# Attention, gated layer and max layer on one core: packed rows turned in another bank, passage reordered, row work moved between engines

### What does this kernel compute?

```python
def _attn_ref(q, k, v, p):                 # q, k, v: (8, 8, 576, 64), p: (8, 8, 32, 64)
    scale = 1.0 / np.sqrt(q.shape[-1])
    def sm_attn(qq, kk, vv):
        s = scale * np.matmul(qq, kk.transpose(0, 1, 3, 2))
        s = s - np.max(s, axis=-1, keepdims=True)
        a = np.exp(s)
        a = a / (np.sum(a, axis=-1, keepdims=True) + 1e-09)
        return np.matmul(a, vv)
    p_packed = sm_attn(p, k, v)
    return sm_attn(q, p_packed, p_packed)

def _moe_ref(x, w_in, w_out, g_ln):        # x: (4608, 512), w_in: (512, 1024)
    h = x @ w_in
    e = np.exp(h - np.max(h, axis=-1, keepdims=True))
    sm = e / (np.sum(e, axis=-1, keepdims=True) + 1e-09)
    solu = h * sm
    mu = np.mean(solu, axis=-1, keepdims=True)
    var = np.mean((solu - mu) ** 2, axis=-1, keepdims=True)
    ln = (solu - mu) / np.sqrt(var + 1e-06) * g_ln
    return ln @ w_out

def _moe2_ref(x, w1, w2, w3, w_out):       # w1, w2, w3: (512, 768), w_out: (768, 512)
    return np.maximum(np.maximum(x @ w1, x @ w2), x @ w3) @ w_out
```

### Which lines change?

1. The turned packed rows get their own place: columns 256 to 511 of the second scores' second bank (bank 3), or of bank 5 for the last batch. They leave the rotation of the two turn banks, and VectorE's part of their copy signals `packedT_first`.
2. The turned a1 is produced, copied and consumed with its last block first, and `pack` waits for each of the three copied parts instead of for all.
3. In the step before the last, `merge` comes before the turned q on TensorE, and ScalarE's order of copies is changed to match.
4. The low part of the second weights of batches 0 and 1 (`lo_a`) is formed in the middle of the next step rather than at a step's end; the single rows centred in the middle steps move a few places forward.
5. The last two rows of w_out are scaled by ScalarE (`scale_w_out`) and freed of their mean by GpSimd (`centre_scaled`), no longer by one VectorE operation for each row.
6. The epsilon of the two attention softmaxes stands in memory beside each sum and is added by a `tensor_reduce` over the pair, no longer by a `tensor_scalar`.

```diff
--- before.py
+++ after.py
@@ -141,11 +141,11 @@
     spare_base = cursor[0]
     m1 = place("m1", [P, QUADS])
     nb1 = place("nb1", [P, QUADS])
-    sum1 = place("sum1", [P, QUADS])
+    sum1 = place("sum1", [P, QUADS, 2])
     sum1_eps = place("sum1_eps", [P, QUADS])
     inv1 = place("inv1", [P, QUADS])
     m2 = place("m2", [P, QUADS, S // NPACK])
-    sum2 = place("sum2", [P, QUADS, S // NPACK])
+    sum2 = place("sum2", [P, QUADS, S // NPACK, 2])
     sum2_eps = place("sum2_eps", [P, QUADS, S // NPACK])
     inv2 = place("inv2", [P, QUADS, S // NPACK])
     pT = place("pT", [P, QUADS, P])
@@ -230,8 +230,9 @@
     v_loaded, q_loaded, p_loaded = sem("v_loaded"), sem("q_loaded"), sem("p_loaded")
     turn_copied = [sem(f"turn_copied{i}") for i in range(2)]
     kT_filled, pT_filled, qT_filled, packedT_filled = sem("kT_filled"), sem("pT_filled"), sem("qT_filled"), sem("packedT_filled")
-    packedT_second = sem("packedT_second")
+    packedT_first, packedT_second = sem("packedT_first"), sem("packedT_second")
     s1_filled, m1_ready, nb1_ready, s1_exp = sem("s1_filled"), sem("m1_ready"), sem("nb1_ready"), sem("s1_exp")
+    eps_ready = sem("eps_ready")
     inv1_step, inv1_ready = sem("inv1_step"), sem("inv1_ready")
     a1T_filled, a1T_copied = sem("a1T_filled"), sem("a1T_copied")
     u_filled = sem("u_filled")
@@ -253,6 +254,7 @@
     weight_hi, weight_split = sem("weight_hi"), sem("weight_split")
     w_out_loaded, gain_ready, share_ready = sem("w_out_loaded"), sem("gain_ready"), sem("share_ready")
     column_filled, mean_filled = sem("column_filled"), sem("mean_filled")
+    w_out_scaled = sem("w_out_scaled")
     centred, w_out_hi, w_out_split = sem("centred"), sem("w_out_hi"), sem("w_out_split")
     h_filled, h_max, h_neg, h_exp, h_used = sem("h_filled"), sem("h_max"), sem("h_neg"), sem("h_exp"), sem("h_used")
     bn_step, inv_step, moments_ready = sem("bn_step"), sem("inv_step"), sem("moments_ready")
@@ -357,7 +359,7 @@
                 names += [("mean",)]
             names += [("k", b + 2, j) for j in range(2, QH + 1)] + [("p", b + 2)]
         if b + 1 >= 0:
-            names += [("q", b + 1, 0), ("q", b + 1, 1), ("packed", b + 1)]
+            names += [("q", b + 1, 0), ("q", b + 1, 1)]
             names += [("q", b + 1, j) for j in range(2, QH + 1)]
         if b == MEAN_STEP:
             names += [("column",)]
@@ -370,6 +372,13 @@
     def turn_before(*name):
 
         return turn_at[name] // 2
+
+    A1_ORDER = (J - 1, *range(J - 1))
+    A1_STARTS = {J - 1: 0, 0: 1, 4: 2}
+
+    def packed_area(b):
+
+        return ps[:, wide_banks[0] + 1 if b == B - 1 else mid_banks[1], QUADS * P:2 * QUADS * P]
 
     def turn_done(*name):
 
@@ -650,6 +659,14 @@
             def w_out_pair(n):
                 c = 2 * n
                 return [w[:, c:c + 2, :] for w in w_out_s] + [weight_raw[n % 2][:, :].rearrange("p (k n) -> p k n", k=2)]
+
+            def centre_scaled(n):
+
+                pool.wait_ge(w_out_scaled, 2)
+                pool.wait_ge(*turn_done("mean"))
+                raw = weight_raw[n % 2][:, :].rearrange("p (k n) -> p k n", k=2)
+                mean = column_mean[:, :].unsqueeze(1).broadcast_to([P, 2, DM])
+                pool.tensor_tensor(raw, raw, mean, ALU.subtract).then_inc(centred, 2)
 
             def hi_w_out(n):
 
@@ -743,6 +760,7 @@
 
             for g in range(QUADS):
                 sub2(B - 1, g)
+            centre_scaled(K1 // 2 - 1)
             hi_w_out(K1 // 2 - 1)
             lo_w_out(K1 // 2 - 1)
             for g in range(QUADS):
@@ -865,7 +883,7 @@
             def turn_a1(b):
 
                 pe.wait_ge(s1_exp, QUADS * b + QUADS)
-                for m in range(J):
+                for m in A1_ORDER:
                     bank = ps[:, a1T_banks[m // 4], :]
                     last = pe.transpose(bank[:, m % 4 * P:(m % 4 + 1) * P], a1[:, m, :, :], ident[:, :])
                     if m % 4 == 3 or m == J - 1:
@@ -878,26 +896,29 @@
                     if b == B - 1:
 
                         pe.wait_ge(h_used, 1)
-                if turn_at["q", b, n] == turn_at["packed", b] + 2:
-
-                    pe.wait_ge(packedT_second, b + 1)
                 turn_rows(bank, q_raw, Q_ORDER[n]).then_inc(qT_filled, 1)
 
             def pack(b):
 
                 pe.wait_ge(v_loaded, 16 * b + 16)
-                pe.wait_ge(a1T_copied, 3 * b + 3)
-                for m in range(J):
+                for m in A1_ORDER:
+                    if m in A1_STARTS:
+
+                        pe.wait_ge(a1T_copied, 3 * b + A1_STARTS[m] + 1)
                     for x in range(2):
                         rows = slice(x * 2 * NPACK, (x + 1) * 2 * NPACK)
                         for g in range(QUADS):
                             last = pe.matmul(ps[rows, u_banks[g], 0:2 * D], a1T[half(g), m, rows],
-                                             v_raw[half(g), 2 * x:2 * x + 2, token_of(m), :], start=m == 0, stop=m == J - 1)
+                                             v_raw[half(g), 2 * x:2 * x + 2, token_of(m), :], start=m == J - 1, stop=m == J - 2)
                 last.then_inc(u_filled, 1)
 
             def turn_packed(b):
-                bank = take_bank("packed", b)
-
+                bank = packed_area(b)
+
+                if b == B - 1:
+                    pe.wait_ge(m_copied[0], b)
+                elif b > 0:
+                    pe.wait_ge(s2_turned, QUADS * b)
                 pe.wait_ge(packed_first, b + 1)
                 pe.wait_ge(packed_second, b + 1)
                 for g in range(QUADS):
@@ -906,7 +927,7 @@
 
             def scores2(b, g):
 
-                pe.wait_ge(*turn_done("packed", b))
+                pe.wait_ge(packedT_first, b + 1)
                 pe.wait_ge(packedT_second, b + 1)
                 pe.wait_ge(*turn_done("q", b, QH - 1))
                 pe.wait_ge(*turn_done("q", b, QH))
@@ -1027,14 +1048,13 @@
                     pack(b + 1)
                 if third and not first:
                     up(0, 1)
+                    merge(b)
                 if second:
                     turn_q(b + 1, 0)
-                if second:
                     turn_q(b + 1, 1)
                     turn_packed(b + 1)
-                if second:
                     turn_q(b + 1, 2)
-                if third:
+                if third and first:
                     merge(b)
                 if second:
                     turn_q(b + 1, 3)
@@ -1275,11 +1295,11 @@
 
                 act.wait_ge(nb1_ready, QUADS * b + g + 1)
                 act.activation(a1[:, :, g, :], scores1_bank(g).rearrange("r (j p) -> r j p", j=J), ACT.Exp,
-                               bias=nb1[:, g:g + 1], scale=SCALE, accum_out=sum1[:, g:g + 1]).then_inc(s1_exp, 1)
+                               bias=nb1[:, g:g + 1], scale=SCALE, accum_out=sum1[:, g, 0:1]).then_inc(s1_exp, 1)
 
             def copy_a1(b, part):
 
-                act.wait_ge(a1T_filled, 3 * b + part + 1)
+                act.wait_ge(a1T_filled, 3 * b + (part + 1) % 3 + 1)
                 n = 4 if part < 2 else 1
                 copy(a1T[:, 4 * part:4 * part + n, :], ps[:, a1T_banks[part], 0:n * P].rearrange("r (j c) -> r j c", j=n))\
                     .then_inc(a1T_copied, 1)
@@ -1293,7 +1313,7 @@
             def copy_packedT(b):
 
                 act.wait_ge(packedT_filled, b + 1)
-                src = turned("packed", b)[:, 0:QUADS * P].rearrange("c (y l n) -> c l y n", l=2, n=NPACK)
+                src = packed_area(b).rearrange("c (y l n) -> c l y n", l=2, n=NPACK)
                 dst = packedT[b % 2][:, :, :].rearrange("c (y l) n -> c l y n", l=2)
                 for jj in range(2):
                     last = copy(dst[half(jj), 1], src[half(1), 1])
@@ -1316,6 +1336,15 @@
                 dst = merged_of(b)[:, g, :]
                 bank = wide_banks[g]
                 copy(dst.rearrange("r (n c) -> r n c", n=WIDE), ps[:, bank:bank + WIDE, :]).then_inc(m_copied[g], 1)
+
+            def scale_w_out(n):
+
+                act.wait_ge(w_out_loaded, 16)
+                act.wait_ge(gain_loaded, 16)
+                act.wait_ge(w_out_split, n - 1)
+                for c in (2 * n, 2 * n + 1):
+                    act.activation(weight_raw[n % 2][:, c % 2 * DM:(c % 2 + 1) * DM], w_out_raw[:, c, :], ACT.Copy,
+                                   scale=gain[:, c:c + 1]).then_inc(w_out_scaled, 1)
 
             def take_packed(b):
 
@@ -1340,7 +1369,7 @@
                     copy_k(b + 2, 2)
                     copy_k(b + 2, 3)
                 if second:
-                    for part in range(3):
+                    for part in (2, 0, 1):
                         copy_a1(b + 1, part)
                 if third and not first:
                     exp_h(0, 0)
@@ -1351,20 +1380,30 @@
                     copy_p(b + 2)
                 if second:
                     take_packed(b + 1)
+                if third and not first:
+                    exp2(b, 1)
+                    copy_m(b, 0)
```

(59 more changed lines are left out.)

### What did one profiled run look like?

How to read it: one execution, slowest core, us unless ns; L and a number is a source line. 1 busy time by engine, 2 the same in 40 slices (tenths; PEclk the granted TensorE clock), 3 DMA queues, 4 the chain that set the end, 5 groups by cost and what they waited for, 6 DMA issues and landing times.

```text
span 1020.5 us, 14952 instructions
## 1 busy us (share of the span) xinstructions
PE 993.5 (97%) x6026; PEld 796.6 (78%) x6026; DVE 594.0 (58%) x960; ACT 356.0 (35%) x583; POOL 269.4 (26%) x228
## 2 busy tenths in 40 slices
PE   6989999999999999999999999999999999999998
PEld 5656567887887887878888888888888888888887
DVE  1788899765865767564655726664365736553121
ACT  5867753333442442333212422224122332122111
POOL 0368753439949992700000000000000000000000
PEclk9999999999999999999999999999999999999999
DMA  8979827226564582235745345453544535432341
GB/s 296 390 259 307 295 102 258 106 103 250 216 224 182 193 317 83 103 113 187 295 161 203 134 176 192 174 212 114 196 175 185 179 131 214 163 140 93 117 161 42
DMA packets 49764, 189.85 MB, mean 186 GB/s; under 512 B 9888, under 2 KB 9888, under 8 KB 39328
## 3 DMA queue, kind: packets, MB, share of 16 engines
q1 hardware_dynamic: 43472, 153.89, 42.4%
q0 software_dynamic: 6224, 35.00, 9.1%
HBM read 141.30 MB, written 47.58 MB: 185 GB/s over the span
## 4 chain that ended last, share of the span: by engine, by line
PE 84%; DVE 8%; ACT 4%; issue 3%; DMA 1%; POOL 0%; SPq 0%; ACTq 0%
PE ps L1171 28%; PE ps L783 27%; PE ps L1203 14%; PE ps L1194 5%; PE ps L1073 3%; PE ps L894 2%; DVE h_lo L1574 1%; PE ps L990 1%; DVE spot L1889 1%; PE ps L797 1%; DVE spot L1880 1%; DMA p_raw<-in_p_dram 1%; PE ps L799 1%; DVE a2T L1662 1%; ACT qT L1248 1%
## 5 line engine op out<-in xcount | busy, mean ns | idle before, releaser
L1171 PE MATMUL ps<-ys,slot 128*128 128x512 f32 x1512 | 345.8, 390 | 0.6
L1171 PEld LDWEIGHTS ps<-ys,slot 128*128 128x128 f32 x1512 | 283.2, 188 | 62.5 <-ACT spot L1248 4.0
L1880 DVE TENSOR_TENSOR spot<-ps,spot 128x512 f32<-128x512 f32 x108 | 74.3, 688 | 104.6 <-PE ps L1171 75.1
L1248 ACT ACTIVATE spot<-ps 128x512 f32<-128x512 f32 x90 | 52.8, 597 | 207.9 <-PE ps L1171 196.8
L783 PE MATMUL ps<-ln_lo,w_out_s_hi 128*128 128x512 f32 x280 | 109.2, 390 | 0.0
L783 PE MATMUL ps<-ln_hi,w_out_s_lo 128*128 128x512 f32 x280 | 109.0, 389 | 0.0
L783 PE MATMUL ps<-ln_hi,w_out_s_hi 128*128 128x512 f32 x280 | 108.9, 389 | 0.0
L1203 PE MATMUL ps<-w_out_s_lo,h_hi 128*128 128x512 f32 x216 | 84.0, 389 | 0.0
L1203 PE MATMUL ps<-w_out_s_hi,h_hi 128*128 128x512 f32 x216 | 84.0, 389 | 0.0
L1203 PE MATMUL ps<-w_out_s_hi,h_lo 128*128 128x512 f32 x216 | 84.0, 389 | 0.0
L1390 ACT ACTIVATE u<-ps,neg_max 128x1024 f32<-128x1024 f32 x36 | 40.2, 1117 | 112.7 <-DVE neg_max L1737 112.7
(11 more groups left out here) (160 smaller groups left out, 1504.0 us busy)
## 6 DMA issues: line engine op xcount, KB each, us to landing
slot<-w_operands SPq DMA_DIRECT2D x36, 1792.0 KB, 7.2
w_operands<-stage POOLq DMA_DIRECT2D x18, 1024.0 KB, 4.9
v_raw<-in_v_dram SPq DMA_DIRECT2D x8, 1152.0 KB, 7.1
q_raw<-in_q_dram SPq DMA_DIRECT2D x32, 288.0 KB, 5.3
y_features<-yst SPq DMA_DIRECT2D x9, 1024.0 KB, 4.8
y_raw<-y_features SPq DMA_DIRECT2D x9, 1024.0 KB, 5.2
out_dram<-spot SPq DMA_DIRECT2D x36, 256.0 KB, 2.0
slot<-w_operands SPq DMA_DIRECT2D x9, 1024.0 KB, 5.1
```

The source lines that it names most:

```text
L1171: last = pe.matmul(ps[:, group_bank(g, k), :], w[:, a - 1, i, kk, :], ys[:, b, j, kk, :], start=n < 4 and kk == 0 and e == 0, stop=kk == K ...
L1248: return act.activation(dst, src, ACT.Copy)
L1880: dve.tensor_tensor(dst[:, :], a, b, op).then_inc(ready, 1)
```

### What were the times without the change?

| what | value |
|---|---|
| time, median of 3 runs | 1023.25 us (1022.72 to 1023.51) |
| time of the profiled execution | 1022.33 us |
| its span | 1020.5 us |
| PE busy | 993.5 us (97%) |
| DVE busy | 594.0 us (58%) |
| ACT busy | 356.0 us (35%) |
| POOL busy | 269.4 us (26%) |

### What did the forecast say?

TensorE, busy 993.5 of 1020.5 us, was taken to bound the kernel. Terms of 2.5 + 1.0 + 1.5 + 1.0 + 1.3 + 0.7 = 8.0 us, cut to 6.8, gave 1016.5 us, range 1012.5 to 1020.5.

### What happened to the run time?

New time over old: 0.993, so faster.

The new kernel takes 1015.63 us (median of 5, 1014.27 to 1016.17) where the kernel before takes 1022.72 us (5 runs beside it): a ratio of 0.993, 95% interval 0.9919 to 0.9941, or 7.1 us less. Run once more, beside other kernels, it took 1014.68 us against 1023.03 us (0.9921, 0.9907 to 0.9934).

A forecast was written before the change was run, and what follows sets the result against it.

The forecast's parts named there:

- The low part and the clock: Second scores' waits for VectorE's transposition at step ends, 2.5 us saved; lower granted clock behind the 2.2 us wait, 1.0 us.
- The epsilon: Last attention step: the epsilon no longer stalls VectorE; with the centring it frees the wait before the turned tile, 0.7 us.
- The centring: Last attention step: VectorE loses 2.77 us of centring, GpSimd does more before its scaling; 0.7 us together with the epsilon.
- the case against: Last step: GpSimd's longer row and ScalarE's waiting exponent idle TensorE 5 us, lowering its clock; about 1025.5 us, slower 0.04.
- The turn bank and the old order: Packed rows' own place removes eight bank waits, 1.5 us; q copied before the second merged copy, last step's start, 1.3 us.
- The reduction of the sum: Across steps, loops over VectorE and ScalarE hand some gain back as new short waits: 8.0 us cut to 6.8.

The follow-up runs named there:

- two moves: New kernel with the second merged batch's low part formed mid step 4, and step 2's turned k and p copied ahead of the exponent: 1015.41 us, 0.9919.
- the third move: Added to the two moves on the new kernel: in steps 2 and 4 VectorE scales its packed rows before the second weights' sums; 1013.06 us, 0.9904.

### Why was the prediction right in its time, and where its terms were wrong?

The forecast was 1016.5 us, within 1012.5 to 1020.5; 1015.63 were measured. Its frame held: TensorE is the limit, it hardly pauses once the gated layer's products run, and the time saved before them reaches the end. The first product of the gated layer's output starts at 156.63 us where it started at 164.36, 7.7 us earlier, and the span is shorter by 7.7 us.

**The main cause.** TensorE waits less for VectorE in the attention steps. Of the 7.7 us, 3.9 lie in one step, which went from 18.55 to 14.64 us: a wait of 2.2 us for VectorE and the lower clock behind it are gone there. Another 2.0 lie in the last stretch, from the last packing product to the first product of the gated layer's output, which went from 34.98 to 32.94 us. Two parts carry most of it. With the low part of the weights put back at the step's end, and the second centred row to its old place, the kernel took 1018.41 us, 2.3 to 2.8 us more, and that step took 18.13 us. With the epsilon added by a tensor_scalar again it took 1018.58 us, 3 us more, and the last stretch took 34.94 us. The others are smaller: a1 in its old order 0.6 us, the packed rows in the turn banks with the old order 0.2 us by the ratios (0.9 us by the medians), the last two rows centred on VectorE no difference (1015.87 us). These last three cannot be told from none, since a difference of two kernels is uncertain by an estimated 1.7 us.

**The low part and the clock** were seen rightly. The forecast took 2.5 us of waiting and 1.0 us of clock, 3.5 us; undoing that part cost 2.3 to 2.8 us, which does not exclude 3.5. In the profiled executions of the two kernels the step became 3.9 us shorter, and the next one, which now holds the work, 0.4 us longer (17.96 to 18.38 us). The split between wait and clock is less sure. With the low part back at the step's end, the granted clock from 60 to 64 us was 0.60 in the profiled execution, where the new kernel has 1.00. The three of its six executions with a lower mean clock took 2.8 us longer than the other three, and those three about 1.5 us longer than the new kernel. In the kernel before the clock is less clear: 33 executions with a mean clock under 1.000 averaged 1023.08 us and four at 1.000 averaged 1022.35 us.

**The epsilon** was the term that was mis-sized. The forecast put it into one sentence with the centring and gave both 0.7 us. It is worth about 3 us, as much as any other part. The kernel before spent 5.9 us on eight additions of a constant to two numbers for each partition, 744 ns each; as a reduction over pairs they take 157 ns each. One of them took 2.02 us. VectorE's timeline of the kernel before and then GpSimd's:

```profile
126.15 2.02 DVE L1599 TENSOR_SCALAR sum_eps<-sum 128x2 f32<-128x2 f32 x1 [0.19 <-ACT a L1277]
```

```profile
125.74 2.40 POOL L663 TENSOR_TENSOR w_out_s_lo<-weight_raw,w_out_s_hi 128x1024 fp32r<-128x1024 f32 x1
```

The addition ends at 128.17 us and GpSimd's operation at 128.14. VectorE's addition waited for GpSimd's, and this could be read before the change was made. In the new kernel with the old form of the addition it is the same: 122.53 to 124.32 us, beside a GpSimd operation that ends at 124.28. An addition with two SBUF inputs waited as well (1018.96 us); only the reduction did not.

**It is worth that only among the others.** The reduction alone in the kernel before gave 1022.05 us against 1023.03, a ratio of 0.9995 with an interval that holds 1. The other waits stood in its trace as before: 2.0 us for the turn banks, 1.9 for the copy of q, and 3.8 for the transposition on VectorE. In the last stretch it gave 0.8 us there and gives 2.0 in the new kernel. Which of the other parts makes the difference is open; no run has the reduction with only one of them.

**The centring** was named as a gain through VectorE's shorter chain. The wait for `u`, 1.5 us before, is 0.6 with the rows centred on VectorE again and 1.7 with the tensor_scalar again, so the reduction removed the larger share of it. The time shows nothing of the 0.6 us, which is within the noise. GpSimd's longer row did not hurt either: the granted clock stays at 1.00, so the case against, 5 us of idle time and a lower clock in the last step, did not come.

**The turn bank and the old order** were priced at 1.5 and 1.3 us, which is too much by about 2 us. The waits did vanish, 2.0 us of them to 0.2 and 1.8 to a new one of 1.0. But with both parts undone and their waits back in the trace, the kernel took 1016.48 us. The forecast summed them as if independent. That they are not is likely but not shown: the new order with the old banks came out higher (1017.74 us), and its slowest execution had a granted clock of 0.50 behind waits of 0.65 and 1.36 us, but the two kernels differ by less than the noise.

**The reduction of the sum** to 6.8 us for loops between engines was fair in kind. The new kernel has waits of 1.2 us for `packedT`, 1.2 for `kT` and 0.7 for `qT`, all new or longer than before. That the total came out within 1 us is in part luck, owed to errors of opposite sign: about 2 us too little for the epsilon, and about 2 us too much for the banks and the order.

### What carries over to other kernels?

Look through the groups of the engines for operations of a few elements whose mean is several times that of their equals: they may wait for something that no semaphore shows. Compare their end with the other engine's timeline. A gain measured by undoing a part is the value of that part among the others, and may be nil when it is made alone; here the reduction gave 0.5 us alone and 3 us among the others. A wait that is removed can come back one operation later, so after each move read where the next one stands: here two moves gave two new waits of 1.1 and 1.2 us, and the third move, which took those away, brought 1013.06 us beside 1014.68.

### What did the runs show of the hardware?

A VectorE addition of two or 18 elements for each partition took up to 2.02 us where GpSimd had an operation with two SBUF inputs under way, and ended with it to within 0.04 us. Three forms of the same addition were compared, by the mean for two elements: tensor_scalar (445 ns), tensor_tensor with both inputs in SBUF (600 ns) and tensor_reduce over pairs (157 ns). The means of the first two differ by when the additions began, not by the form. An operation of GpSimd cut in four with no pause between them did not let an addition in sooner than the third end, 1.51 us after its start.

Beside a tensor_scalar of GpSimd, of 2.77 us, it is otherwise. In the kernel before an addition took 0.46 us from 149.62 us, while GpSimd's operation ran from 149.01 to 151.79. In the new kernel with the old addition one took 1.06 us from 81.68 us, and GpSimd's, which began then, ended 1.7 us after it. Both are longer than the 0.18 us of an undisturbed one, and neither lasted until GpSimd's end.

It goes both ways. In the kernel before a GpSimd operation that takes 2.78 us in the new kernel took 3.89 us, beside a VectorE subtraction with two SBUF inputs that had begun earlier; VectorE's timeline and then GpSimd's:

```profile
57.38 2.90 DVE L1574 TENSOR_TENSOR a_odd<-a2T,a_odd 128x1152 fp32r<-128x1152 f32 x1
```

```profile
59.02 3.89 POOL L691 TENSOR_SCALAR m_even<-merged_first 128x1024 fp32r<-128x1024 f32 x1
```

VectorE's ended at 60.28 us, 1.26 us after GpSimd's had begun, and GpSimd's is 1.11 us longer than usual. The Trainium skill, "SBUF — State Buffer", section "Who interferes with whom", has this as a lock that goes to whichever starts first, for the whole of its instruction. These two operations and the additions beside GpSimd's two-input operations agree. The additions beside its tensor_scalar, let in before its end, do not.

The granted clock fell behind single waits of 2.2 us (0.73 over the next 4 us) and 2.7 us (0.60), and behind two waits of 0.65 and 1.36 us that ended 2.5 us apart (0.50). In the profiled execution of the new kernel, whose longest wait once the steps run is 1.3 us, it stayed at 1.00. The same kernel need not do the same in every execution: with the low part at the step's end three of six had a lower mean clock.
